# A recurrent attention scan with two MLPs: merge operands in two buffers, and the opening in another order

## The edit

The merge operands `ob`, `f1` and `fz` lose their axis over the two halves of the partitions and get two buffers, one for each parity of the chunk, each with a semaphore of its own. X and G multiply only the 32 partitions that hold data, and in the cycles G of the even chunk and X of the odd one are issued in turn. The K for the next cycle's K·K has a tile of its own (`kg`), apart from the K of the chunk that is scanned (`kz`). The opening issues both X at once, ScalarE's queue stores the first inverse, and the third weight piece and the next loads stand behind the loads of the merge operands. In the first product block of each token tile, the third product alone waits for the low part of x. Half of the first cycle's last placement goes by ScalarE's queue.

```diff
+def three_products(nc, out, lhs_hi, lhs_lo, rhs_hi, rhs_lo, first, last, low_ready=None):
     nc.tensor.matmul(out, lhs_hi, rhs_hi, start=first, stop=False)
     nc.tensor.matmul(out, lhs_lo, rhs_hi, start=False, stop=False)
+    if low_ready is not None:
+        nc.tensor.wait_ge(*low_ready)
     return nc.tensor.matmul(out, lhs_hi, rhs_lo, start=False, stop=last)
...
-        "fz": ([P, 2, PAIRS, CH], F32, 1), "f1": ([P, 2, PAIRS, HALF], F32, 1), ...
-        "ob": ([P, PAIRS, HALF], F32, 1), ...
+        "kg": ([P, PAIRS, CH], F32, 1), ...
+        "fz": ([P, PAIRS, CH], F32, 2), "f1": ([P, PAIRS, HALF], F32, 2), ...
+        "ob": ([P, PAIRS, HALF], F32, 2), ...
... SyncE: the opening
             load_kn(0)
             load_piece(0)
             load_piece(1)
-            load_piece(2)
-            sp.wait_ge(s.qk_done, 1)
-            load_k(1, True)
+            load_k(1)
             load_v(1)
-            sp.dma_start(rows_of[2][:], kn[2]).then_inc(s.rows_in2, 16)
-            sp.wait_ge(s.ob_zero, 3)
             load_ob(0)
-            sp.wait_ge(s.kk_done, 4)
-            load_piece(4)
-            sp.wait_ge(s.fz_zero, 1)
-            store_f(0)
+            load_ob(1)
+            sp.wait_ge(s.fz_zero, 2)
             load_f1(0)
             load_fz(0, [1])
+            load_f1(1)
+            load_fz(1)
+            sp.dma_start(rows_of[2][:], kn[2]).then_inc(s.rows_in2, 16)
+            load_piece(2)
             for c in (2, 3):
                 sp.wait_ge(s.cg_ready, c + 1)
                 store_blocks(c, BLOCKS, s.b_stored)
                 store_beside(c, s.o_stored)
             load_blocks(1)
-            sp.wait_ge(s.x_done, 1)
-            load_ob(1)
-            load_f1(1)
-            sp.wait_ge(s.fd_done, 1)
-            load_fz(1)
...
             load_piece(3)
-            sp.wait_ge(s.qk_done, 2)
-            load_k(4, False)
+            sp.wait_ge(s.kk_done, 4)
+            load_piece(4)
+            load_kg(4)
+            load_k(2)
... SyncE: the cycles
+            def load_inverse(c):
+                load_ob(c)
+                load_f1(c)
+                load_fz(c)
...
                 if more:
-                    sp.wait_ge(s.kk_done, 2 * g + 1)
-                    load_k(2 * g + 1, False)
+                    load_kg(2 * g + 1)
...
                     store_f(1)
-                    load_ob(2)
-                    load_f1(2)
-                    load_fz(2)
+                    load_inverse(2)
+                    load_inverse(3)
                 if more:
-                    sp.wait_ge(s.kk_done, 2 * g + 2)
-                    load_k(ca, True)
                     sp.wait_ge(s.cg_ready, 2 * g + 2)
                     store_blocks(2 * g + 1, BLOCKS, s.b_stored)
                     store_beside(2 * g + 1, s.o_stored)
-                sp.wait_ge(s.x_done, ca + 1)
-                load_ob(cb)
-                load_f1(cb)
-                if more:
                     load_blocks(g)
+                if g < LAST:
+                    load_kg(2 * g + 2)
                 load_v(cb)
-                sp.wait_ge(s.fd_done, ca + 1)
-                load_fz(cb)
-                sp.wait_ge(s.qk_done, ca + 1)
-                load_k(cb, True)
+                load_k(cb)
...
                     store_f(g)
-                    load_ob(cb + 1)
-                    load_f1(cb + 1)
-                    load_fz(cb + 1)
+                    load_inverse(cb + 1)
+                    load_inverse(cb + 2)
... TensorE
+            def x_product(c, b, p, h):
+                return nc.tensor.matmul(bank[64 * h + HALF:64 * h + 64, b, p * HALF:(p + 1) * HALF], d.ob[c % 2][half(h, HALF), p, :],
+                                        d.f1[c % 2][half(h, HALF), p, :], start=True, stop=True)
+
+            def g_product(c, b, p, h):
+                low = slice(64 * h + HALF, 64 * h + 64)
+                return nc.tensor.matmul(bank[64 * h:64 * h + HALF, b, p * HALF:(p + 1) * HALF], d.xt[low, p, :],
+                                        d.fz[c % 2][low, p, HALF:CH], start=True, stop=True)
...
+            def g_beside_x(c, b_g, b_x):
...
+                for p in range(PAIRS):
+                    for h in range(2):
+                        last_g = g_product(c, b_g, p, h)
+                        last_x = x_product(c + 1, b_x, p, h)
...
             qk(0, 0)
-            x_block(0, 4)
-            g_block(0, 5)
+            x_block(0, 2)
+            x_block(1, 3)
+            g_block(0, 2)
             f_d(0)
-            x_block(1, 2)
+            g_block(1, 3)
             pe.wait_ge(s.sw_zero, 1)
             y(0)
             su(0)
             k_s(1)
-            g_block(1, 3)
             qk(1, 0)
... VectorE: sums(2) and norms(2) move behind take_fd(1)
... ScalarE: the opening
-            for i in range(START_HI):
-                split_high(i)
+            split_high(0)
+            act.wait_ge(s.solved, 1)
+            act.dma_start(dram_n[0].rearrange("c b s p j i -> (c b s p) j i"), d.sol_b[:]).then_inc(s.ns_stored, 16)
+            act.dma_start(dram_f[0].rearrange("c b s p j i -> (c b s p) j i"), d.sol_f[:]).then_inc(s.fs_stored, 16)
+            split_high(1)
+            root(1)
             act.wait_ge(s.fs_stored, 16)
...
-            root(1)
-            take_x(0, 4)
-            take_g(0, 5)
-            take_x(1, 2)
+            take_x(0, 2)
+            take_g(0, 2)
+            take_x(1, 3)
+            split_high(2)
+            take_g(1, 3)
+            take_y(0)
             root(2)
-            take_y(0)
-            take_g(1, 3)
             take_y(1)
+            act.wait_ge(s.y_ready, 4)
+            place_half(nc.scalar, 0, 0)
```

More of the change, by code:

```diff
@@ L69, in allocate @@
     return t
-def three_products(nc, out, lhs_hi, lhs_lo, rhs_hi, rhs_lo, first, last):
+def three_products(nc, out, lhs_hi, lhs_lo, rhs_hi, rhs_lo, first, last, low_ready=None):
     nc.tensor.matmul(out, lhs_hi, rhs_hi, start=first, stop=False)
     nc.tensor.matmul(out, lhs_lo, rhs_hi, start=False, stop=False)
+    if low_ready is not None:
+        nc.tensor.wait_ge(*low_ready)
     return nc.tensor.matmul(out, lhs_hi, rhs_lo, start=False, stop=last)
@@ L126, in build @@
     scan = {
-        "kz": ([P, PAIRS, CH], F32, 1), "qa": ([P, 2, PAIRS, CH], F32, 1), "nz": ([P, 2, PAIRS, HD], F32, 1),
+        "kz": ([P, PAIRS, CH], F32, 1), "kg": ([P, PAIRS, CH], F32, 1), "qa": ([P, 2, PAIRS, CH], F32, 1), "nz": ([P, 2, PAIRS, HD], F32, 1),
         "sw": ([P, 2 * WIDE + CH - HD], F32, 1), "v_t": ([P, WIDE], F32, 1), "d_t": ([P, WIDE], F32, 1),
-        "fz": ([P, 2, PAIRS, CH], F32, 1), "f1": ([P, 2, PAIRS, HALF], F32, 1), "xt": ([P, PAIRS, HALF], F32, 1),
-        "ob": ([P, PAIRS, HALF], F32, 1), "cg": ([P, PAIRS, CH], F32, 1), "y67": ([P, BATCH, STEPS, CH], F32, 1),
+        "fz": ([P, PAIRS, CH], F32, 2), "f1": ([P, PAIRS, HALF], F32, 2), "xt": ([P, PAIRS, HALF], F32, 1),
+        "ob": ([P, PAIRS, HALF], F32, 2), "cg": ([P, PAIRS, CH], F32, 1), "y67": ([P, BATCH, STEPS, CH], F32, 1),
         "sol_b": ([P, HALF, HALF], F32, 1), "sol_f": ([P, HALF, HALF], F32, 1), "sol_tmp": ([P, HALF * HALF // 4], F32, 1),
@@ L158, in build @@
     rows = raw["rows"]
-    kz_of = [d.kz, *first["kz_first"]]
+    kg_of = [d.kz, *first["kz_first"]]
     cg_of = [d.cg, *first["cg_first"]]
@@ L206, in his_before @@
         return sum(len(pieces[j][1]) for j in range(i))
[L209 to L215, removed]
     LAST = CYCLES - 1
@@ L223, in build @@
         s = named({name: ctx.enter_context(nc.semaphore(name)) for name in (
-            "units_ready kz_zero kt_zero qa_zero fz_zero nz_zero sw_zero ob_zero mask_ready "
+            "units_ready kz_zero kt_zero kg_zero qa_zero fz_zero nz_zero sw_zero mask_ready "
             "beta_in rows_in0 rows_in1 rows_in2 rows_in ssq_ready root_ready norm_link c_ready cs_in "
-            "kz_in kt1_in kt2_in kt3_in q_in kn_in v_in fz_in ob_in f1_in "
+            "kz_in kt1_in kt2_in kt3_in kg_in q_in kn_in v_in fz_in0 fz_in1 ob_in0 ob_in1 f1_in0 f1_in1 "
             "kk_done cg_ready b0_stored o0_stored b_stored o_stored solb_in sol_link dve_link solved fs_stored ns_stored "
@@ L237, in build @@
         o_out = [s.o_out0, s.o_out1]
+        fz_in, ob_in, f1_in = [s.fz_in0, s.fz_in1], [s.ob_in0, s.ob_in1], [s.f1_in0, s.f1_in1]
         ph, px, po = bank[:, 3, :], bank[:, 0:3, :], bank[:, 6:8, :]
@@ L302, in features, with place_half, load_k @@
             return a[c // 2, :, :, batch_units(c, r), :].rearrange("h e u t -> e h u t")
+        def place_half(queue, i, h):
+            for j in range(KD):
+                queue.dma_start(d.x_raw[64 * h + HD:64 * h + 64, j, :],
+                                d.y67[64 * h + 16 * j:64 * h + 16 * j + 16].rearrange("p b s t -> p (b s t)")).then_inc(s.xq_in, 16)
         @block.sync
         def _(sp):
-            def load_k(c, scanned):
+            def load_k(c):
+                if c > 0:
+                    sp.wait_ge(s.qk_done, c)
```

(126 more changed lines are left out.)

## What the kernel has to compute

```python
# attention: q, k, v (4, 8, 768, 48), beta (4, 8, 768); the state starts at zero
k_n = k / (norm(k) + 1e-6)
for t in range(768):
    y[t] = q[t] @ state                        # read before the update
    v_old = k_n[t] @ state
    state = state + beta[t] * outer(k_n[t], v[t] - v_old)
# y as 3072 tokens x 384 features
x = maximum(y @ w_in, 0) ** 2 @ w_out          # w_in (384, 2048), w_out (2048, 384)
h = maximum(maximum(x @ w1, x @ w2), x @ w3)   # w1, w2, w3 (384, 768)
out = h @ w_out2                               # (768, 384)
```

## Baseline

| what | value |
|---|---|
| median of 3 runs | 937.59 us (935.25 to 943.99) |
| profiled execution | 938.16 us, span 936.3 us |
| TensorE matmul busy | 841.8 us (90%) |
| VectorE, ScalarE, GpSimd busy | 426.7, 265.6, 281.0 us |
| mean granted TensorE clock | 0.965 of full speed |
| 40 to 60 us: TensorE busy, granted clock, DMA share | 0.0 us, 0.50, 0.95 |
| 60 to 80 us: the same | 6.70 us, 0.50, 0.59 |
| 108.7 to 133.2 us: the same | 23.72 us, 0.91, 0.92 |
| second solve, on GpSimd | first product 77.09, last operation starts 116.3 and takes some 2.1 us |
| its store issued | 125.26 us |
| first product of the first MLP | 108.74 us |
| small transfers between DRAM and SBUF, issue to landing, 69 to 79 us | 3.55 to 4.18 us |

### One profiled run, no edit

The page is one execution under the profiler, slowest core; times in us unless marked ns, Lnnn a source line. Parts: engine busy times, 40 slices in busy tenths (PEclk is TensorE's granted clock), DMA queues, the critical chain, the costliest instruction groups (busy, mean ns, idle before and its releaser), DMA issues.

```text
span 936.3 us, 20917 instructions
## 1 busy us (share of the span) xinstructions
PE 841.8 (90%) x9148; PEld 714.3 (76%) x9148; DVE 426.7 (46%) x641; ACT 265.6 (28%) x464; POOL 281.0 (30%) x392
## 2 busy tenths in 40 slices
PE   1215599988999899989999999999999999999998
PEld 1215478867888788878888888887888989898988
DVE  5935465573656366646545534434413232323231
ACT  2111253223223322332233234542222222221221
POOL 3146898821960187018600000820000000000000
PEclk9857799999999999999999999999999999999999
DMA  6975583246323642263223153012010202010000
GB/s 163 223 154 120 137 184 99 85 111 153 98 65 75 160 101 67 71 160 81 65 64 92 36 133 96 1 51 68 1 68 1 68 1 68 1 67 1 34 1 35
DMA packets 130828, 76.28 MB, mean 81 GB/s; under 512 B 96816, under 2 KB 112688, under 8 KB 130736
## 3 DMA queue, kind: packets, MB, share of 16 engines
q1 hardware_dynamic: 128480, 73.89, 31.7%
q10 hardware_dynamic: 2256, 1.05, 0.4%
HBM read 53.18 MB, written 20.45 MB: 79 GB/s over the span
## 4 chain that ended last, share of the span: by engine, by line
PE 78%; SPq 8%; DMA 6%; DVE 4%; issue 2%; ACT 1%; ACTq 0%; DVEq 0%
PE psum L73 23%; PE psum L75 22%; PE psum L74 22%; PE psum L690 3%; DMA dram_f<-sol_f 2%; PE psum L624 2%; SPq L343 2%; PE psum L697 2%; SPq L389 2%; PE psum L651 1%; PE psum L676 1%; PE psum L662 1%; SPq L338 1%; PE psum L636 1%; SPq L379 1%
## 5 line engine op out<-in xcount | busy, mean ns | idle before, releaser
L990 DVE TENSOR_TENSOR sq<-relu 128x512 f32<-128x512 f32 x96 | 77.6, 809 | 156.4 <-ACT relu L1126 156.2
L75 PE MATMUL psum<-x_lo,wb 128*128 128x512 f32 x324 | 126.1, 389 | 0.0
L74 PE MATMUL psum<-x_hi,wb 128*128 128x512 f32 x324 | 126.1, 389 | 0.0
L73 PE MATMUL psum<-x_hi,wb 128*128 128x512 f32 x324 | 126.0, 389 | 0.0
L73 PE MATMUL psum<-x_hi,win 128*128 128x512 f32 x288 | 117.4, 408 | 9.5 <-DVE x_lo L979 8.4
L1126 ACT ACTIVATE relu<-psum 128x512 f32<-128x512 f32 x96 | 57.3, 597 | 217.5 <-PE psum L75 217.5
L106 POOL TENSOR_TENSOR sol_tmp<-sol_b,sol_f 128x31 f32<-128x31 f32 (+15 forms) x155 | 90.9, 587 | 89.2 <-DMA sol_b<-dram_b 77.4
L73 PE MATMUL psum<-sq_hi,wout 128*128 128x512 f32 x288 | 114.3, 397 | 1.0 <-DVE sq_lo L995 1.0
L75 PE MATMUL psum<-x_lo,win 128*128 128x512 f32 x288 | 114.1, 396 | 0.0
L74 PE MATMUL psum<-x_hi,win 128*128 128x512 f32 x288 | 114.0, 396 | 0.0
L75 PE MATMUL psum<-sq_lo,wout 128*128 128x512 f32 x288 | 112.5, 391 | 0.0
(11 more groups left out here) (99 smaller groups left out, 1215.8 us busy)
## 6 DMA issues: line engine op xcount, KB each, us to landing
kz<-in_kT SPq DMA_DIRECT2D x40, 192.0 KB, 3.6
v_t<-in_vn SPq DMA_DIRECT2D x12, 384.0 KB, 4.1
qa<-in_qT SPq DMA_DIRECT2D x24, 192.0 KB, 3.9
nz<-in_kn SPq DMA_DIRECT2D x24, 192.0 KB
x2T<-x SPq DMA_DIRECT2D x6, 768.0 KB, 4.2
x_raw<-x2T SPq DMA_DIRECT2D x6, 768.0 KB, 4.5
out_dram<-o_t SPq DMA_DIRECT2D x24, 192.0 KB, 1.9
raw_wb<-in_w SPq DMA_DIRECT2D x18, 192.0 KB, 4.6
```

The source lines that it names most:

```text
L73: nc.tensor.matmul(out, lhs_hi, rhs_hi, start=first, stop=False)
L74: nc.tensor.matmul(out, lhs_lo, rhs_hi, start=False, stop=False)
L75: return nc.tensor.matmul(out, lhs_hi, rhs_lo, start=False, stop=last)
L990: nc.vector.tensor_tensor(d.sq[:], d.relu[:], d.relu[:], ALU.mult).then_inc(s.sq_ready, 1)
```

## Expected

The prediction took the opening, where the change acts, to be bound by a chain of waits, not work. Its sum was 937.6 − 11.5 (opening) − 8 (later cycles) + 1 (new queueing) = 919 us, range 909 to 930.

## Measured

The edit hardly moved the run time (+0.5%).

| | kernel before | changed kernel |
|---|---|---|
| median | 939.25 us (20 runs) | 942.84 us (20 runs, 937.7 to 944.66) |
| ratio to before | 1 | 1.005, 95% interval 1.0033 to 1.0066 |
| profiled execution, span | 938.16 us, 936.3 us | 940.67 us, 938.9 us |
| mean granted TensorE clock | 0.965 | 0.953 |
| TensorE matmul busy, 9148 matmuls in both | 841.8 us | 850.2 us |

The account below looks back on a forecast made before the run.

Parts of the forecast that it names:

- The opening is bound by a chain of waits: Opening: an earlier store of the first inverse starts X(0) near 52, y(0) near 63, first product near 87 instead of 108.7.
- The slower way that was named: Opening: eight more small loads and a bulk piece delay the second solve 15 us, giving 945 us; slower by over 1%: 0.05.
- Not all survives: First cycle: second solve ends near 111, X(2) moves from 133.2 to about 119.5, TensorE stands about 9 us; net gain 11.5.
- Own buffers take away 7.8 and 2.5 us of waits: Later cycles: separate buffers remove 7.8 us of waits before X and 2.5 us before K·K; counted as 8 us.
- +1 us for new queueing: Term of the sum: new queueing adds 1 us to the forecast time.
- Pairing G and X gives next to nothing: X and G blocks: 64 products already cost 1.14 us, about what other blocks cost, so pairing gives next to nothing.

## Afterwards

### Why the prediction was wrong

The forecast was 919 us, faster with a chance of 0.83; the kernel went from 939.25 to 942.84 us. The main cause is the order of one queue in the later cycles. The change reloads both chunks' merge operands together, and so puts eight transfers ahead of the K load that the next K·K needs. TensorE waited 17.6 us for that load in three cycles, and its granted clock in the 20 us around two of the waits was 0.74 where it had been 0.99 and 1.00. With that one reload moved behind the K load, the waits fell to 4.6 us and the kernel took 925.26 us, 1.6% less than before. The stretch from the third chunk's output y to the eleventh's, y(2) to y(10) below, fell from 369.2 to 349.7 us.

- **"The opening is bound by a chain of waits; X(0) near 52, y(0) near 63, the first MLP product near 87 us."** Right in its mechanism and nearly in size: X of chunk 0 started at 50.1, y of chunk 0 at 62.8 and the first MLP product at 92.4 us, against 63.3, 81.0 and 108.7 before. The early store from ScalarE's queue landed in 3.65 us instead of 9.43. The slower way that was named, the small loads delaying the second solve by 15 us, did not come about: the solve began 5.9 us earlier.
- **"Not all survives: X of chunk 2 needs GpSimd's second solve, and TensorE stands about 9 us before it."** Right in its mechanism: it stood 7.9 us. With 12 of that solve's 31 steps left out, the wait was gone and the kernel took 932.5 us instead of 942.8. The sizes were off: X came at 124.2 us instead of 119.5. The solve began at 71.2 us as hoped, but ended at 117.6 instead of near 111, because it ran 46.3 us and not the 41.3 us of before. The lead at y(2) was 8.5 us, not 11.5. In two other traces with the same opening it was less, 2.7 us with the K load first and 5.4 us with G and X not in turn, as the solve began at 77.0 and 72.8 us.
- **"Own buffers take away 7.8 and 2.5 us of waits; I count 8."** The number came out by luck. With the K load put first again, the stretch from y(2) to y(10) took 349.7 us against 357.9 before, 8.2 us less, but TensorE's idle time in it fell by only 2.0 us (12.8 to 10.8). The waits before X fell as foreseen, from 7.0 to 2.0 us; those before K·K rose, from 2.5 to 4.6, and the others by 0.9. The other 6.2 us is busy time: the 16 blocks of G and X in the stretch held TensorE for 14.3 us instead of 18.2 (each product counted from its start to the next one's), which the prediction had put at next to nothing, and the last 2.3 us go with a granted clock of 1.00 instead of 0.99. No run has the buffers without the other parts of the change.
- **"+1 us for new queueing."** This is the term that failed. It measured 19.5 us (369.2 − 349.7): TensorE was idle 10.3 us longer (the waits for K 13.0 us longer, other waits 2.7 shorter), and busy 9.2 us longer for the same matmuls, at a mean granted clock of 0.96 instead of 1.00. The medians give 17.6 us. The prediction saw eight more small loads in the opening, and named them as the way to a slower time there; it didn't look for the same eight loads in the cycles, where the diff shows them as plainly: they are the last line of one cycle, and the K load is the first of the next.
- **"Pairing G and X gives next to nothing."** Wrong, though small: the 128 products of the two blocks took 1.22 us in turn and 2.05 us in sequence, in five cycles. With the pairing undone the kernel took 945.75 us, 2.9 us more, though the intervals overlap.

Summed in the profiles: 8.5 us won up to y(2), 11.3 lost up to y(10), 0.2 won behind it, so 2.6 us longer (938.9 against 936.3).

Why the solve took 5 us longer was not tested by a run made for it, but the traces show where the time went. In the kernel before, VectorE's squares of the third tile of rows (`rows_first`) ran just ahead of the solve; the change moved them, and they fell inside it. The same product of the solve took 0.61 us before:

```profile
74.55 1.74 DVE L851 TENSOR_TENSOR rows_first<-rows_first 128x1536 f32<-128x1536 f32 x1
...
87.84 0.61 POOL L106 TENSOR_TENSOR sol_tmp<-sol_b,sol_f 128x231 f32<-128x231 f32 x1
```

and 2.88 us in the changed kernel:

```profile
80.58 0.59 POOL L108 TENSOR_TENSOR sol_tmp<-sol_b,sol_f 128x220 f32<-128x220 f32 x1
80.75 1.94 DVE L930 TENSOR_TENSOR sw<-psum,c_swap 64x768 f32<-64x768 f32 x2
...
81.95 2.88 POOL L108 TENSOR_TENSOR sol_tmp<-sol_b,sol_f 128x231 f32<-128x231 f32 x1
82.62 1.74 DVE L873 TENSOR_TENSOR rows_first<-rows_first 128x1536 f32<-128x1536 f32 x1
```

All five kernels with the changed opening have one such operation of the solve, of 2.5 to 3.0 us. It is not the same step in each, but always the one beside `rows_first`, and it ends 0.5 us after it. That is 2.3 of the 5 us. The rest is most likely VectorE's MLP work: the solve began 21 us ahead of the first MLP product instead of 32 (92.4 − 71.2, 108.7 − 77.1), and so had more of it beside it. The Trainium skill, in SBUF — State Buffer, section "SBUF: two separate sides", says that the pair of ports that VectorE and GpSimd share "is an exclusive lock, not a bandwidth split", held for a whole instruction by whichever starts first, and counts VectorE's operations with two SBUF inputs among those that take it. That GpSimd's operation lasts until VectorE's is over agrees with it; which of them takes the lock does not show so in these traces, where the operation that was held up is recorded as starting 0.2 to 0.8 us before the other.

### What to carry to other kernels

Where one queue carries everything in order, an earlier load delays those behind it: list what now stands between the last event and the load that ends TensorE's next wait, and count the issue times (some 0.5 us each here, 4.5 us for eight). A lead won in the opening counts only up to the next engine that runs at its own pace, here GpSimd's solve; ask what begins it and how long it lasts. Double buffers allow a later reload as well as an earlier one: with the reload that wasn't urgent put last, the kernel went from 942.8 to 925.3 us. And a total that comes out isn't yet a mechanism that was right: compare busy time and idle time apart.

### What the runs showed of the hardware that wasn't expected

- A wait of 5.5 to 6.3 us in the middle of dense work was followed by blocks at half speed: K·K took 1.99 us instead of 1.16, X 1.92 instead of 1.20, and the stretch of 20 us around it was granted 0.74 instead of 1.00. The granted clock was 0.50 for 10.2 us, from 1.2, 3.1 and 1.4 us ahead of the wait's end. Waits of 0.7 and 2.2 us left it at 1.00 with the K load first, but short waits were not always free: after waits of 3.0 and 3.1 us in the kernel before, and one of 2.0 us with the K load first, it was 0.50 for 3.4 us.
- Products of 32 x 32 issued in turn for two blocks on different partitions held TensorE for 1.22 us for all 128, hardly longer than the 1.11 us of one block of 64 alone.
- GpSimd's solve of the same 31 steps took 41.3 us in the opening of the kernel before, 46.3 us in that of the changed one, and 44.9 us beside the MLP (from 229.4 us on, before).
